# Attention pairs: where the last row maxima and the shift row of a pair's second head are computed

**Trace summary.** One profiled execution on the slowest core, in us unless ns is written; L12 is line 12 of the kernel. 1 busy time (PEld: TensorE's weight loads), 2 busy tenths in 40 slices (PEclk: granted clock), 3 DMA queues, 4 the chain that ended last, 5 costly groups with the idle time before them and its releaser, 6 DMA issues.

```text
span 634.7 us, 10689 instructions
## 1 busy us (share of the span) xinstructions
PE 617.3 (97%) x3205; PEld 543.4 (86%) x3205; DVE 411.5 (65%) x733; ACT 393.8 (62%) x604; POOL 357.5 (56%) x271
## 2 busy tenths in 40 slices
PE   8899999999999999999999999999999999999996
PEld 6789989999999998888888888888878888898885
DVE  5787878787787855342336776327777457877682
ACT  3667777787878688544346664446656463767761
POOL 5837778796969675465555445554445814332321
PEclk9999999999999999999999999999999989999999
DMA  7676656565665723444455656574444657999810
GB/s 199 166 157 156 175 130 173 119 177 124 172 157 152 159 51 92 125 148 145 141 163 172 212 168 226 166 232 133 149 132 125 242 174 233 405 398 402 292 42 26
DMA packets 75291, 111.17 MB, mean 175 GB/s; under 512 B 12017, under 2 KB 38987, under 8 KB 75260
## 3 DMA queue, kind: packets, MB, share of 16 engines
q1 hardware_dynamic: 73138, 107.10, 56.6%
q0 software_dynamic: 1600, 3.10, 1.3%
q10 hardware_dynamic: 522, 0.59, 0.3%
HBM read 76.58 MB, written 13.45 MB: 142 GB/s over the span
## 4 chain that ended last, share of the span: by engine, by line
PE 55%; issue 22%; POOL 15%; DVE 3%; ACT 3%; DMA 1%; POOLq 1%; SPq 0%; ACTq 0%; DVEq 0%
PE value_ps L787 13%; POOL wo_lo L1866 7%; PE bank L1039 6%; PE work_ps L736 5%; PE bank L865 5%; POOL wi_lo L1862 5%; PE score_ps L762 4%; PE score_ps L769 4%; PE bank L1079 3%; PE bank L1050 3%; POOL probs_lo L1816 2%; PE bank L1025 1%; PE bank L875 1%; PE bank L877 1%; PE bank L876 1%
## 5 line engine op out<-in xcount | busy, mean ns | idle before, releaser
L1816 POOL TENSOR_TENSOR probs_lo<-probs,probs_hi 128x772 fp32r<-128x772 f32 x60 | 115.3, 1922 | 50.4 <-ACT probs L1164 50.2
L1424 DVE TENSOR_REDUCE half_max<-work_ps 128x1 f32<-128x384 f32 x180 | 97.7, 554 | 21.6 <-PE work_ps L736 16.8
L1157 ACT ACTIVATE probs_hi<-score_ps 128x768 fp32r<-128x768 f32 x96 | 78.2, 814 | 51.7 <-PE score_ps L769 51.3
L1866 POOL TENSOR_TENSOR wo_lo<-raw_rows,wo_hi 128x512 fp32r<-128x512 f32 x48 | 63.0, 1312 | 83.4 <-ACT wo_hi L1233 83.3
L1528 DVE TENSOR_TENSOR gf<-bank,sig 128x512 f32<-128x512 f32 x48 | 33.2, 691 | 96.9 <-ACT sig L1247 96.7
L1247 ACT ACTIVATE sig<-bank 128x512 f32<-128x512 f32 x48 | 28.7, 598 | 102.1 <-PE bank L865 102.0
L1862 POOL TENSOR_TENSOR wi_lo<-raw_rows,wi_hi 128x512 fp32r<-128x512 f32 x48 | 71.2, 1484 | 32.6 <-ACT wi_hi L1187 31.0
L787 PE MATMUL value_ps<-probs_hi,v_hi 128*128 128x386 f32 x192 | 66.5, 346 | 5.9 <-ACT den L1176 3.1
L736 PE MATMUL work_ps<-k_mask,q_mask 76*128 76x384 f32 x184 | 64.2, 352 | 1.8 <-DVE half_max L1424 1.6
L787 PE MATMUL value_ps<-probs_hi,v_lo 128*128 128x386 f32 x192 | 65.7, 342 | 0.0
L787 PE MATMUL value_ps<-probs_lo,v_hi 128*128 128x386 f32 x192 | 65.7, 342 | 0.0
(11 more groups left out here) (241 smaller groups left out, 1438.7 us busy)
## 6 DMA issues: line engine op xcount, KB each, us to landing
w_raw<-in_moe_w SPq DMA_DIRECT2D x8, 2048.0 KB, 12.9
raw_rows<-in_moe_w_in SPq DMA_DIRECT2D x48, 256.0 KB, 3.0
raw_rows<-in_moe_w_out SPq DMA_DIRECT2D x48, 256.0 KB, 2.7
w_raw<-in_moe_w SPq DMA_DIRECT2D x16, 512.0 KB, 4.0
w_more<-in_moe_w SPq DMA_DIRECT2D x4, 2048.0 KB, 13.7
q_hh<-hi_rows SPq DMA_DIRECT2D x32, 192.0 KB, 3.6
expert_rows<-pad_rows SPq DMA_DIRECT2D x19, 257.0 KB, 4.7
raw_q<-in_q SPq DMA_DIRECT2D x8, 384.0 KB, 3.3
```

The source lines that it names most:

```text
L1157: act.activation(probs_hi[s % RING][:, :, 0:HALF], score_ps[s % 2][:, :, 0:HALF], ACT.Exp, scale=float(D) ** -0.5)
L1424: dve.tensor_reduce(half_max[a][:, x, h:h + 1], ps, AX.X, ALU.max).then_inc(work_free, 1)
L1816: pool.tensor_tensor(probs_lo[s % RING][:], full[:], probs_hi[s % RING][:].bitcast(F32), ALU.subtract).then_inc(probs_pool, 1)
L1866: pool.tensor_tensor(wo_lo[:, s, :], raw_out[:, s, :], wo_hi[:, s, :].bitcast(F32), ALU.subtract).then_inc(wo_ready, 1)
```

**Starting point.**

| | before |
|---|---|
| median of 3 runs | 635.15 us |
| the profiled execution's own time, its span | 636.66 us, 634.7 us |
| attention (first to last score matmul) | 16.7 to 248 us |
| TensorE busy (PE) | 617.3 us, 97% |
| VectorE, ScalarE, GpSimd busy | 65%, 62%, 56% |
| idle of PE ahead of first value products (value_ps<-probs_hi,v_hi) | 5.9 us, 3.1 of it put down to ScalarE's den |

**Task.**

```python
B, H, S, D, bits = 2, 8, 768, 64, 6
q_bucket = bits_of(q @ proj > 0); k_bucket = bits_of(k @ proj > 0)
scores = scale * (q @ k.T)
scores = where(q_bucket[:, None] == k_bucket[None, :], scores, -1e9)
attn = exp(scores - scores.max(-1)); attn = attn / (attn.sum(-1) + 1e-9)
x = attn @ v            # then the feed-forward layer and the experts
```

**Patch.** Of the five items left over to the second head's own pair, two M now stand in step 0, none in step 1, and two M and the MT in step 2: both M at place 4, between the scores and the first values, and the MT at place 9, behind the fifth value matmul. VectorE takes the items of a step ahead of the step's other work, so its part moves along. In the queue of SyncE's transfers the second head's query feature and the shift row now come behind the key features and the gathering of the sums.

```diff
-LEFT_ITEMS = [_M[20:23], _M[23:24] + _MT[1:2]]
+LEFT_ITEMS = [_M[20:22], [], _M[22:24] + _MT[1:2]]
...
-LEFT_TODO = [range(LEFT, LEFT + len(LEFT_ITEMS[0])), range(LEFT + len(LEFT_ITEMS[0]), NI)]
+_LEFT_ENDS = LEFT + np.cumsum([0] + [len(x) for x in LEFT_ITEMS])
+LEFT_TODO = [range(int(a), int(b)) for a, b in zip(_LEFT_ENDS[:-1], _LEFT_ENDS[1:])]
...
-LEFT_PLACES = [(1, 4, 7), (0, 6)]
+LEFT_PLACES = [(2, 7), (), (4, 4, 9)]
...
                 spread_feature(p + 1, 1 - u, 0, "q")
-                lay_shift(p, u, 1)
-                spread_feature(p + 1, 1 - u, 1, "q")
                 for a in (0, 1):
                     spread_feature(p + 1, 1 - u, a, "k")
                 if not first:
                     gather_sums(p - 1)
+                sp.wait_ge(work_free, NI * p + at(p, "M", 1, KT - 1, 1) + 1)
+                spread_feature(p + 1, 1 - u, 1, "q")
+                lay_shift(p, u, 1)
                 spread_parts(p + 1, 1 - u, 0)
```

**Effect.** New time over old: 1.007, so slower.

The changed kernel took 640.50 us (median of 9 runs), the kernel before on the same chips 636.43 us: a ratio of 1.007 with a 95% interval from 1.0048 to 1.0092. It is slower by 0.7%, and the forecast range, 633.6 to 638.2 us, did not hold it. The kernel before was itself 1.28 us slower in these runs than on record (636.43 against 635.15); 635.15 x 1.007 = 639.6 us lies outside the range as well. The profiled executions have spans of 638.8 us (changed) and 634.7 us (before).

A forecast was written before the change was run, and what follows sets the result against it. TensorE was taken to pace the attention nearly everywhere; gain about 0, 0.7 us for inserting the transpose and 0.7 us for its waits were summed as +1.2 us or so, giving 636.2 us, range 633.6 to 638.2.

The forecast's parts named there:

- the hole would be filled for nothing: TensorE's 0.77 us idle before step 2's first values, in seven pairs: GpSimd's low part ends it, so moving two M gains about 0.
- The prediction's rival: At step 2, den and not GpSimd ends TensorE's idle time: up to 0.4 us saved per pair, about 632.8 us; faster: 0.17.
- the transfers put later in SyncE's queue are not needed for several steps and so cost nothing: In SyncE's queue: the transfers put later are not needed for several steps; no time was added for them.
- a transpose behind the hole costs 0.1 us: MT after step 2's first values, now on TensorE's own path: inserting it costs about 0.1 us, 0.7 us over seven pairs.
- it would wait 0.1 us out of a possible 0 to 0.3: MT at step 2 stalls TensorE for VectorE's maxima: 0 to 0.3 us, taken as 0.1, another 0.7 us over seven pairs.

**Why the prediction was wrong, and which parts of it held.**

**The main cause.** The changed kernel was slower by 0.7% (1.0048 to 1.0092) for two reasons: in the last pair a later shift row held up the first feed-forward loads in SyncE's queue, and in each of seven pairs TensorE stood at the moved transpose for a row maximum that was not ready. With the last pair's weight loads (and the gathering of its sums) put ahead of its shift row the ratio fell to 1.003 (1.0014 to 1.0046); with the transpose of the row maxima also put where its input was ready, behind the first score matmul of step 3, it fell to 1.0005 (0.9995 to 1.0014). The wait in the queue thus cost the last pair about 1.7 us by the trace (last stretch 20.94 us, 19.25 without it), and TensorE's standing at the transpose about 0.26 us in each middle pair (period 29.56 us, 29.30 without it), beside 0.1 us for its insertion.

**That the hole would be filled for nothing: right.** The prediction read that the idle time ahead of a pair's first values ends with GpSimd's low part of step 0, though the row named ScalarE's den. The values began 0.24 us behind the end of that low part in the kernel before (114.24), in the changed kernel (114.63) and with only the transpose moved (146.63). ScalarE's den ended within 0.03 us of it in the first and the third (114.26, 146.66), which alone would leave both in question; in the changed kernel it ended 0.34 us ahead of it (114.29), and nothing came of that. The exception is the first pair that has left-over items: its wait was 0.22 us for den, its first values came at 55.14 against 55.13 us in a run that was 0.41 us late, so about 0.4 us was won there. The prediction's rival, that den ends the hole and the moved work is saved, was true of that one pair.

**That the transfers put later in SyncE's queue are not needed for several steps and so cost nothing: the step that failed.** It was argued for the features, the shift row and the sums, and for them it holds: with the queue's order changed alone the period stayed at 29.18 us. But the queue was not followed to its end. In the last pair other transfers stand behind the shift row, the first feed-forward weights. They were issued at 235.63 instead of 230.16 us (2.74 us behind the last pair's first values instead of 0.91 ahead), ScalarE stood 1.70 us for one ahead of its exponentials, and the stretch from the last pair's first values to the first feed-forward matmul grew from 18.31 to 20.94 us. With the loads put ahead it was 19.25 us. This term was 0 in the sum and should have been about 1.7 us.

**That a transpose behind the hole costs 0.1 us: right.** 0.10 us with the maxima ready long before (period 29.28 us against 29.18).

**That it would wait 0.1 us out of a possible 0 to 0.3: the second step that failed, a term mis-sized.** From the first values to the next scores the changed kernel took 1.50 us instead of 1.14, so 0.26 us beyond the insertion. When the maximum would be ready was forecast rightly. The prediction had it 1.0 to 1.3 us behind the first values (115.5 to 115.8 against 114.48; its own terms add up to 115.4 to 115.7) and the transpose's turn 0.9 behind them; measured are 1.07 (115.94 against 114.87) and 0.97 (115.84), so the maximum was 0.10 us late, as taken. Two errors on the way there nearly cancelled: VectorE's low part came 0.37 us earlier against the first values and not up to 0.6, since it first had to read the values of the pair before (un), and the two maxima behind it took 1.01 us together and not 1.12. What was left out is the hand-over: the transpose began 0.14 us behind the end of the row maximum (116.08 against 115.94), so TensorE stood 0.24 us and not 0.10. In the first such pair the wait was 0.68 us, and in the last pair the first values to the next scores took 1.65 us (232.89 to 234.54) instead of 1.14.

**The sum.** 0.7 us for the insertion and 0.7 us for waits were forecast. That is 1.4 us; the prediction wrote 1.2 "or so", and its 636.2 us holds 1.05. Its rival's 632.8 us comes out as 633.05 by its own terms (7 x 0.4 less 7 x 0.1). By the trace 1.41 us were lost up to the last pair and 2.63 us in it. The 1.41 us are 0.40 won ahead of the first values of the first pair with left-over items, 0.49 lost in that pair, 0.11 won in the pair behind it and 1.43 lost in the next four. The 0.11 is not the change's doing: in the trace of before VectorE waited 0.47 us for the gathered sums in that pair, in that of the changed kernel 0.12. Of the last pair's 2.63 us, 2.28 lie ahead of the first values of its second head (13.96 against 11.68): about 1.73 are the queue (13.96 against 12.23 with the loads ahead of the shift row) and 0.51 the transpose, its insertion and its stand (1.65 against 1.14). The remaining 0.35 us, from there to the first feed-forward matmul, is not the change's: this part took 6.63 us before and 6.98 in the changed kernel, and 7.02 in a kernel in which only the queue's order in the other pairs was changed.

**What stays open.** The kernel before with only the queue's order changed in the pairs ahead of the last was timed at 1.0027 (1.0009 to 1.0045), while its trace shows the middle pairs' period unchanged. The kernel with both causes taken away keeps that order and was timed at 1.0005 (0.9995 to 1.0014), so the order is not held to cost anything, but the number has no explanation here. Nor was it tried to make GpSimd's chain shorter. By these readings, as an estimate, that alone could shrink the hole by some 0.3 us in the changed kernel, where den ends 0.34 us ahead of the low part, and by next to nothing in the kernel before, where both end together.

**What to carry to other kernels.**

Before filling a hole, find every engine that must be ready at its end; if the latest is not reached by the work that is moved, the filling gives nothing, however neatly it fits. Follow what the moved work feeds: its result comes later by more than its own place, since the consumer's engine has a list of its own, and the hand-over between engines belongs in the sum (0.14 us here). Do not take the wait that a profile names for the whole cost of a stand on the bounding engine: here a stand of 0.07 us cost as much as one of 0.24. And when a wait is put later in a queue that takes its transfers in order, look at the first and the last round of the loop as well, for what stands behind it there.

**What the runs showed of the hardware that was not expected.**

A stand cost TensorE more than the wait that is named. Where the transpose came 0.24 us behind its turn, and where it came, one place later, 0.07 us behind, TensorE took 1.87 us from the first value matmul to the item behind the next scores, and the pair was no shorter (29.59 us, against 29.56 with the earlier place). Only without a stand was it 29.30 us. Two parts of this can be read. At both places the transpose starts 0.14 us behind the end of the row maximum (116.08 against 115.94, 115.46 against 115.32). And one place later the third matmul behind the transpose starts 0.65 us after it (115.46 to 116.11), where it is 0.47 us with a transpose that needs no wait (147.82 to 148.29): 0.07 and 0.18 us there, against 0.24 and nothing with the earlier place. TensorE's weight loads (PEld) for the scores next to the transpose, one place later and then behind the first score matmul of step 3:

```profile
115.66 0.30 PEld L764 LDWEIGHTS score_ps<-q_hh,k_hl 128*128 128x128 f32 x2
```

```profile
115.16 0.19 PEld L765 LDWEIGHTS score_ps<-q_hh,k_hl 128*128 128x128 f32 x1
```

Behind the stand the load begins with its matmul (115.66 and 115.67); without one it begins 0.17 us ahead of it (115.16 and 115.33). What held the load back no run shows.

VectorE's normalising (xf, from un and rden, both in SBUF) next to GpSimd's low weights took one of two forms in the last pair. Timelines of the kernel before and of the kernel with only the queue's order changed:

```profile
243.05 0.61 DVE L1469 SCALAR_TENSOR_TENSOR xf<-un,rden 128x384 f32<-128x384 f32 x1
```

```profile
242.58 1.78 DVE L1470 SCALAR_TENSOR_TENSOR xf<-un,rden 128x384 f32<-128x384 f32 x1
```

```profile
241.91 2.92 POOL L1862 TENSOR_TENSOR wi_lo<-raw_rows,wi_hi 128x512 fp32r<-128x512 f32 x2
```

```profile
241.40 2.55 POOL L1863 TENSOR_TENSOR wi_lo<-raw_rows,wi_hi 128x512 fp32r<-128x512 f32 x2
```

Either xf took 0.61 us and the two low weights 2.92 us, or xf 1.78 us and they 2.55. The start of xf against theirs differs by 0.04 us (1.14 and 1.18). Over the seven traces, xf took 0.61 us where it started 1.12 and 1.14 us behind them, and 1.71 to 1.78 where it started 1.18 to 1.26 behind. The slow form of xf came in five of the seven, changed kernel or not, and in these the part from the first values of the last pair's second head to the first feed-forward matmul took 6.94 to 7.02 us instead of 6.63 and 6.64. The Trainium skill ("GPSIMD Engine Reference", section Specifications) states that GpSimd's interfaces to SBUF are shared with VectorE, with contention for VectorE's instructions that have two SBUF inputs. These rows agree with it: in each form one of the two is longer than in the other, xf by 1.17 us or the low weights by 0.37.
